# Three unused tensors that shift where the operands of the products begin in a partition of SBUF

## The chip, the cores and the metric

The kernel runs on one core of one Trainium2 chip. The metric is the device time of one execution in microseconds (us), as the median of several executions. The profile is that of one execution.

## What is computed

Three stages follow each other: attention with a block-wise causal mask over 4 batches of 8 heads (576 tokens, 64 numbers per head), a feed-forward layer over 2304 tokens (512 to 1024 to 512, with a softmax-weighted activation and a layer norm), and a mixture of 8 experts, of which each token takes one.

```python
# attention: q, k, v are (4, 8, 576, 64)
scores = scale * np.matmul(q, k.transpose(0, 1, 3, 2))
scores = np.where(block_i >= block_j, scores, -1e9)      # blocks of 64 tokens
attn = softmax(scores)
out = np.matmul(attn, v)
# feed-forward layer: x is (2304, 512), w_in (512, 1024), w_out (1024, 512)
h = x @ w_in
solu = h * softmax(h)
ln = (solu - mean) / np.sqrt(var + 1e-06) * g_ln
x = ln @ w_out
# experts: w1 (8, 512, 1024), w2 (8, 1024, 512)
e_idx = np.argmax(x @ w_gate, axis=1)
for e in range(8):
    h = np.maximum(x[mask] @ w1[e], 0.0)
    out[mask] = gate_w * eom * (h @ w2[e])
```

## The kernel before, in words

**Products.** Every product of 32-bit numbers is made from two parts: a number is split into a high part in TensorE's own reduced 32-bit type (`F32R`) and the remainder, the low part, in the same type. A product is then the sum of three: high by high, high by low, low by high. ScalarE and VectorE (in places GpSimd) make the parts. All these operands are 4 bytes per number. In a matmul of TensorE one operand is stationary: up to 128 columns of it are loaded into the array by an LDWEIGHTS, which the profile shows as engine PEld. The other one, the moving operand, streams through in up to 512 columns.

**Attention** (lines 51 to 541). Sixteen pairs of heads are worked through, two in a turn of the loop. Per pair TensorE makes the scores (L478, L479, L484, L485, up to 512 moving columns of `k_hi` or `k_lo` against `q_st`), adds the mask (L486, bf16), transposes the exponentials (L503), and multiplies them with the values (L512, 64 to 320 moving columns of `pt_hi` or `pt_lo` against 64 columns of `v_hi` or `v_lo`). L541 and L543 transpose the inverse sums.

**Feed-forward layer** (`solu_and_route`). Eighteen tiles of 128 tokens. Per tile: 24 matmuls of 512 moving columns in `up` (L1112), 8 transposes (L1121), 24 matmuls of 512 columns in `down` (L1132), and the small ones of the gate (L1141, L1147, L1154, L1155). The moving operands are the weights, which lie in `w2_hi` and `w2_lo`; the stationary ones lie in `w1_hi` and `w1_lo`, which are not yet used as weights here. That is why the profile names the operands `w_hi` and `w_lo`.

**Experts** (`experts`). A table says which tile of rows belongs to which expert. Twenty-one slots are worked through in this run. Per slot: 24 matmuls of 512 columns in `up` (L1485), 4 transposes of the rows of a later slot (L1455), 24 matmuls of 512 columns in `down` (L1517), and 8 transposes of the hidden numbers (L1500). The moving operands are slices of `w1_hi`, `w1_lo`, `w2_hi`, `w2_lo` whose half is picked by a register; the stationary ones are `moe_x_hi`, `moe_x_lo`, `moe_ht_hi`, `moe_ht_lo`.

**Where the buffers lie.** The allocator gives each tensor the next free address from the left end of a partition of SBUF (`sb`), or from the right end downwards (`right`), in steps of 32 bytes. The first tensor of the left side, `table`, takes 608 bytes of a partition; nearly every tensor behind it has a size that is a multiple of 128 bytes. `moe_x_row` is 8256 bytes, 64 over such a multiple. So the start of a tensor modulo 128 is set by the few odd sizes ahead of it. The order of the instructions on every engine is written by hand and doesn't depend on addresses.

Of the kernel before, what the change touches and what calls it, by code (L numbers as in the profile page):

```python
# [13 lines left out]
F32 = mybir.dt.float32  # L14
# [8 lines left out]
P = 128  # L23
# [1184 lines left out]
def experts(nc, w1, w2, w_raw, routed, out, table, const, exp_w):  # L1208
# [13 lines left out]
    with ExitStack() as ctx:  # L1222
        def sb(name, shape, dt):
            return ctx.enter_context(nc.sbuf_tensor("moe_" + name, shape, dt))
# [6 lines left out]


        x_row = sb("x_row", [P, UNROLL, ROW], F32)
        x_hi = sb("x_hi", [P, 2, D], F32R)
        x_lo = sb("x_lo", [P, 2, D], F32R)
        hid = sb("hid", [P, F], F32)
# [309 lines left out]
def program(nc, qT, kT, v, w_in, w_out, g_ln, w_gate, w1, w2, out):  # L1546
    routed = nc.dram_tensor("routed", (DUMP + P, ROW), F32, kind="Internal").ap()
    with ExitStack() as ctx:
        def sb(name, shape, dt):
            return ctx.enter_context(nc.sbuf_tensor(name, shape, dt))  # L1550

        def right(name, shape, dt):
            return ctx.enter_context(nc.sbuf_tensor(name, shape, dt, side="right"))

        table = sb("table", [1, 6, SLOTS], I32)
        const = {"ident": sb("ident", [P, P], F32)}
        exp_w = {n: right(n, [P, 2, FIRST_W1, CHUNK], F32R) for n in ("w2_hi", "w2_lo")}
        exp_w["raw_in"] = [ctx.enter_context(nc.semaphore(f"raw_in_{c}")) for c in range(CHUNKS)]
        exp_w["high"] = ctx.enter_context(nc.semaphore("w_high"))
        exp_w["low"] = ctx.enter_context(nc.semaphore("w_low"))  # L1560
        with ExitStack() as first:
            def sb1(name, shape, dt):
                return first.enter_context(nc.sbuf_tensor(name, shape, dt))

            xT = sb1("xT", [P, PAIRS * SEQ], F32)

            weights = [exp_w[n][:, half].rearrange("p c (a n) -> p (c a) n", a=2)
                       for half in (0, 1) for n in ("w2_hi", "w2_lo")]
            attention(nc, qT, kT, v, w_in, w_out, g_ln, xT, *weights, const)
            exp_w |= {n: right(n, [P, 2, FIRST_W1, CHUNK], F32R) for n in ("w1_hi", "w1_lo")}  # L1570
            w_raw = right("w_raw", [P, CHUNKS, CHUNK], F32)
            xT_tiles = xT[:, :].rearrange("p (c t) -> p c t", c=DC)
            solu_and_route(nc, w_gate, w1, w2, w_raw, routed, xT_tiles, *weights, table, const, exp_w)
        experts(nc, w1, w2, w_raw, routed, out, table, const, exp_w)
# [33 lines left out]
```

## Time and profile before

| | before |
|---|---|
| median of 3 executions | 819.12 us (818.87 to 819.96) |
| the profiled execution | 819.02 us |
| its span, first to last instruction | 817.2 us |
| TensorE busy | 734.1 us, 90% of the span |
| VectorE, ScalarE, GpSimd busy | 463.8, 382.5, 241.1 us |
| granted TensorE clock, mean | 0.967 of full speed |

Matmuls overlap: a row's duration runs from its start to a modelled end, by which time the next one has begun. For the rate at which matmuls follow each other, read the starts of successive rows, not the durations. The profile gives starts to 10 ns, so the distance is read over many rows.

### The profile page before, as it was taken

To read this page: it belongs to the slowest core of one execution; us is meant where nothing else is said; L and a number is where in the kernel's file an instruction comes from. 1 tells how busy PE (TensorE), PEld (TensorE's weight loads), DVE (VectorE), ACT (ScalarE), POOL (GpSimd) and SP (SyncE) were. 2 spreads that over 40 slices of the span, in tenths; PEclk is the share of its full clock that TensorE was granted. 3 is DMA by queue.
4 is the path that set the end of the run, shared out by engine and by line. 5 is a ranking of instruction groups with operands and counts; after the bars stand their busy time and mean duration, and the time that the engine had idled before them with its cause. 6 is when DMAs were issued, how large, how long until landed. Compare 5 with 4: busy or idle time off the path is not lost. (4 is left out here: it accounts for less than half of the span.)

```text
span 817.2 us, 15691 instructions
## 1 busy us (share of the span) xinstructions
PE 734.1 (90%) x4201; PEld 606.5 (74%) x4202; DVE 463.8 (57%) x1137; ACT 382.5 (47%) x822; POOL 241.1 (30%) x241
## 2 busy tenths in 40 slices
PE   3899999999987999999999986299999989999982
PEld 2787787778775788888888874278888878887871
DVE  3878788787854676757575762634431156253313
ACT  3778777888860232322323421244532265444335
POOL 0756666575734222222222251000100001011002
PEclk9999999999998999999999997599999999999996
DMA  6554636454300030000000030756261158171600
GB/s 157 119 144 105 154 89 155 105 141 119 95 9 16 1 116 27 21 17 26 13 26 13 27 116 27 232 187 242 89 209 40 39 184 298 32 252 52 227 34 9
DMA packets 33955, 80.97 MB, mean 99 GB/s; under 512 B 4784, under 2 KB 8880, under 8 KB 33904
## 3 DMA queue, kind: packets, MB, share of 16 engines
q1 hardware_dynamic: 29808, 69.58, 29.0%
q0 software_dynamic: 3520, 9.74, 3.1%
q10 hardware_dynamic: 576, 1.06, 0.4%
q8 instruction: 21, 0.34, 0.2%
q14 instruction: 30, 0.25, 0.1%
HBM read 68.51 MB, written 13.69 MB: 101 GB/s over the span
## 5 line engine op out<-in xcount | busy, mean ns | idle before, releaser
L1318 POOL DMA_INDIRECT out<-moe_y,moe_token x25 | 29.2, 1167 | 274.0 <-ACT moe_y L1347 273.5
L374 DVE TENSOR_REDUCE att_neg_max<-att_s_ps 128x1 f32<-128x512 f32 (+3 forms) x112 | 58.0, 542 | 42.2 <-PE att_s_ps L479 21.5
L1404 DVE TENSOR_TENSOR moe_ht_lo<-moe_ht_ps,moe_ht_hi 128x1024 fp32r<-128x1024 f32 x25 | 30.6, 1223 | 87.8 <-ACT moe_ht_hi L1341 87.8
L293 ACT CAST att_pt_hi<-att_t_ps 128x512 fp32r<-128x512 f32 (+2 forms) x128 | 58.0, 479 | 47.9 <-PE att_t_ps L503 42.3
L1485 PE MATMUL moe_h_ps<-w_hi,moe_x_hi 128*128 x168 | 69.0, 411 | 4.8 <-DVE moe_x_lo L1400 2.2
L1517 PE MATMUL moe_y_ps<-w_hi,moe_ht_hi 128*128 x168 | 68.2, 406 | 2.2 <-DVE moe_ht_lo L1404 2.2
L381 DVE TENSOR_TENSOR att_pt_lo<-att_t_ps,att_pt_hi 128x512 fp32r<-128x512 f32 (+2 forms) x128 | 66.7, 541 | 1.8 <-ACT att_pt_hi L293 1.4
L1485 PE MATMUL moe_h_ps<-w_lo,moe_x_hi 128*128 x168 | 67.1, 399 | 0.0
L1485 PE MATMUL moe_h_ps<-w_hi,moe_x_lo 128*128 x168 | 67.0, 399 | 0.0
L1517 PE MATMUL moe_y_ps<-w_hi,moe_ht_lo 128*128 x168 | 66.3, 395 | 0.0
L1517 PE MATMUL moe_y_ps<-w_lo,moe_ht_hi 128*128 x168 | 66.3, 395 | 0.0
L226 POOL TENSOR_TENSOR att_q_st<-att_q_raw,att_q_st 64x1152 fp32r<-64x1152 f32 x15 | 40.0, 2667 | 84.8 <-DVE att_q_st L386 84.8
L1415 DVE TENSOR_TENSOR w_lo<-w_raw,w_hi 128x1024 f32 x48 | 55.6, 1220 | 13.8 <-ACT w_hi L1358 13.0
L484 PE MATMUL att_s_ps<-att_k_hi,att_q_st 128*128 128x512 f32 (+3 forms) x128 | 51.7, 404 | 12.4 <-DVE att_k_lo L390 12.4
L1112 PE MATMUL ffn_h_ps<-w_hi 128*128 128x512 f32 x144 | 57.3, 398 | 3.9 <-POOL w_lo L742 3.9
L1132 PE MATMUL ffn_y_ps<-w_hi 128*128 128x512 f32 x144 | 60.5, 420 | 0.0
L1337 ACT ACTIVATE moe_hid<-moe_h_ps 128x1024 f32<-128x1024 f32 x25 | 25.7, 1028 | 73.2 <-PE moe_h_ps L1485 73.2
L791 POOL DMA_INDIRECT routed<-ffn_row,ffn_place_u x18 | 18.5, 1029 | 138.9 <-DVE ffn_place_u L971 138.9
L1132 PE MATMUL ffn_y_ps<-w_lo,w_hi 128*128 128x512 f32 x144 | 57.3, 398 | 0.0
L1132 PE MATMUL ffn_y_ps<-w_hi,w_lo 128*128 128x512 f32 x144 | 57.2, 397 | 0.0
L1112 PE MATMUL ffn_h_ps<-w_lo,w_hi 128*128 128x512 f32 x144 | 57.0, 396 | 0.0
L1112 PE MATMUL ffn_h_ps<-w_hi,w_lo 128*128 128x512 f32 x144 | 56.9, 395 | 0.0
(235 smaller groups left out, 1937.8 us busy)
## 6 DMA issues: line engine op xcount, KB each, us to landing
w_raw<-in_w SPq DMA_DIRECT2D x64, 512.0 KB, 5.6
att_k_raw<-in_kT SPq DMA_DIRECT2D x32, 288.0 KB, 4.5
att_q_raw<-in_qT SPq DMA_DIRECT2D x32, 288.0 KB, 4.3
moe_x_row<-routed SPq DMA_DIRECT2D x25, 258.0 KB, 3.2
att_v_raw<-in_v SPq DMA_DIRECT2D x32, 160.0 KB, 2.8
att_w_raw<-in_w_in SPq DMA_DIRECT2D x8, 256.0 KB, 4.1
att_w_raw<-in_w_out SPq DMA_DIRECT2D x8, 256.0 KB, 3.7
routed<-ffn_padding SPq DMA_DIRECT2D x4, 258.0 KB, 4.1
```

Source lines behind the costliest of these rows:

```text
L226: g.tensor_tensor(q_st[HD:P, b], q_raw[HD:P, :].rearrange("p (h s) -> p h s", h=2), q_st[HD:P, b].bitcast(F32), ALU.subtract).then_inc(q_s ...
L293: done = nc.scalar.copy(dst(pt_hi), src)
L374: done = v.tensor_reduce(neg_max[:, b, c:c + 1], score[u][:, c0:c0 + min(P * (i + 1), SEQ)], AX_X, ALU.max, negate=True)
L381: done = v.tensor_tensor(dst(pt_lo), src, dst(pt_hi).bitcast(F32), ALU.subtract)
L484: t.matmul(score[u][:, c0:c0 + w], lhs, k_hi[:, b, h, 0:w], start=True, stop=False)
L1112: done = t.matmul(h_ps[:, b, n * 512:(n + 1) * 512], xs[:, b, k, :], ws[:, 2 * k + n, :], start=(k == 0 and a == 0), stop=(k == DC - 1 and ...
L1132: done = t.matmul(y_ps[:, :], cs[:, b, k * P:(k + 1) * P], ws[:, k, :], start=(k == 0 and a == 0), stop=(k == FC - 1 and a == 2))
L1318: g.indirect_dma_start(out, bass.IndirectOffsetOnAxis(ap=token[:, k:k + 1], axis=0), y[:, k % 2], None, bounds_check=TOKENS - 1, oob_is_er ...
L1404: v.tensor_tensor(ht_lo[:, :], ht_ps[:, :], ht_hi[:, :].bitcast(F32), ALU.subtract).then_inc(ht_lo_ready, 1)
L1415: v.tensor_tensor(lo[:, bass.ds(1 - par, 1), k, :], w_raw[:, c, :], hi[:, bass.ds(1 - par, 1), k, :].bitcast(F32), ALU.subtract).then_inc( ...
L1485: done = t.matmul(h_ps[:, n * 512:(n + 1) * 512], xs[:, b, k * P:(k + 1) * P], ws[:, bass.ds(par, 1), k, n * 512:(n + 1) * 512], start=(k ...
L1517: done = t.matmul(y_ps[:, :], hs[:, k * P:(k + 1) * P], ws[:, bass.ds(par, 1), c, n * D:(n + 1) * D], start=(k == 0 and a == 0), stop=(k = ...
```

## The change

Three tensors that nothing reads or writes are allocated: `line_left`, 32 bytes of a partition, behind `table` on the left; `line_right`, 96 bytes, first on the right; and `moe_line_row`, 64 bytes, behind `moe_x_row`.

```diff
         x_row = sb("x_row", [P, UNROLL, ROW], F32)
+        sb("line_row", [P, 16], F32)
         x_hi = sb("x_hi", [P, 2, D], F32R)
...
         table = sb("table", [1, 6, SLOTS], I32)
+        sb("line_left", [P, 8], F32)
+        right("line_right", [P, 24], F32)
         const = {"ident": sb("ident", [P, P], F32)}
```

The two programs have the same instructions in the same order on each engine; only addresses differ. Start in a partition, in bytes modulo 128, read from the two built programs:

| operand | part | before | after |
|---|---|---|---|
| `k_hi`, `k_lo`, `pt_hi`, `pt_lo` | moving, attention | 96 | 0 |
| `q_st`, `v_hi`, `v_lo`, `prob_*` | stationary, attention | 96 | 0 |
| `w1_*`, `w2_*`, every slice that a product takes | moving in both layers, stationary in the feed-forward layer | 96 | 0 |
| `moe_x_hi`, `moe_x_lo`, `moe_ht_hi`, `moe_ht_lo`, `moe_hid` | stationary, experts | 32 | 0 |
| `ident` | moving, transposes | 96 | 0 |
| `moe_x_row`, its four rows in turn | stationary, L1455 | 96, 112, 0, 16 | 0, 16, 32, 48 |
| `ffn_row`, its two rows | stationary, L1141 | 96, 112 | 0, 16 |
| `mask_diag`, `half_sel`, `inv_wide` | L486, L541 | 32 | 64 |
| `ffn_wg`, its slices | moving, L1147, 16 columns | 0 or 64 | 32 or 96 |

## Rows read from the trace of the kernel before

**Rows 1.** The page: span, and busy time of each engine with its instructions.

```profile
span 817.2 us, 15691 instructions
PE 734.1 (90%) x4201; PEld 606.5 (74%) x4202; DVE 463.8 (57%) x1137; ACT 382.5 (47%) x822; POOL 241.1 (30%) x241
```

**Rows 2.** Busy time by stretch: attention, feed-forward, experts; two stretches inside the layers.

```profile
core 0: us, PE busy (x) PEld busy (x) DVE busy (x) ACT busy (x) POOL busy (x), PEclk, DMA share, GB/s
12.40:249.00 236.60, 216.19 (x1664) 183.00 (x1664) 180.03 (x384) 178.82 (x519) 138.07 (x129) 0.99 0.45 112
249.00:503.00 254.00, 246.45 (x1246) 203.28 (x1246) 158.14 (x524) 71.57 (x144) 71.24 (x77) 0.98 0.10 35
526.00:795.00 269.00, 261.87 (x1245) 213.12 (x1246) 103.22 (x140) 116.69 (x137) 24.26 (x20) 0.99 0.44 149
...
300.00:367.00 67.00, 67.00 (x354) 56.03 (x354) 44.03 (x150) 19.32 (x41) 16.61 (x15) 1.00 0.05 20
...
666.00:790.00 124.00, 123.11 (x586) 100.13 (x585) 50.94 (x67) 55.16 (x65) 11.24 (x9) 1.00 0.49 167
```

**Rows 3.** Waits of TensorE in the whole span: total, times, longest (the three named).

```profile
PE att_t_ps L541 <- POOL att_inv_wide L249: 8.4, 14, 0.6
PE att_o_hi L512 <- DVE att_pt_lo L381: 5.8, 16, 1.2
...
PE ffn_h_ps L1112 <- POOL w_lo L742: 3.9, 2, 3.3
```

**Rows 4.** The chain that ended last, experts: start, us, what.

```profile
592.95 0.44 PE moe_x_ps L1455 x4
593.39 5.59 PE moe_y_ps L1517 x24
598.98 0.87 PE moe_ht_ps L1500 x8
599.85 5.61 PE moe_h_ps L1485 x24
605.46 0.44 PE moe_x_ps L1455 x4
...
617.98 0.44 PE moe_x_ps L1455 x4
...
630.49 0.44 PE moe_x_ps L1455 x4
```

**Rows 5.** TensorE's instructions in time, experts: first and last of 23.

```profile
643.51 0.39 PE L1517 MATMUL moe_y_ps<-w_lo,moe_ht_hi 128*128 x1
...
648.64 0.39 PE L1517 MATMUL moe_y_ps<-w_hi,moe_ht_lo 128*128 x1
```

**Rows 6.** The same, feed-forward: first and last of 16; a group's beginning, first and last of 11.

```profile
464.42 0.39 PE L1132 MATMUL ffn_y_ps<-w_hi 128*128 128x512 f32 x1
...
467.82 0.39 PE L1112 MATMUL ffn_h_ps<-w_hi 128*128 128x512 f32 x1
...
499.98 0.39 PE L1132 MATMUL ffn_y_ps<-w_lo,w_hi 128*128 128x512 f32 x1
...
502.26 0.39 PE L1132 MATMUL ffn_y_ps<-w_hi,w_lo 128*128 128x512 f32 x1
```

**Rows 7.** Half clock: clock of that stretch (seventh column), first and last of 10 matmuls.

```profile
493.10:499.90 6.80, 6.80 (x21) 5.31 (x21) 1.83 (x15) 0.60 (x3) 0.00 (x0) 0.50 0.00 1
...
494.61 0.63 PE L1132 MATMUL ffn_y_ps<-w_lo,w_hi 128*128 128x512 f32 x1
...
498.45 0.63 PE L1132 MATMUL ffn_y_ps<-w_lo,w_hi 128*128 128x512 f32 x1
```

**Rows 8.** TensorE's instructions in time, attention: products of 128, 512 and 320 columns.

```profile
150.94 0.22 PE L512 MATMUL att_o_lo<-att_pt_hi,att_v_hi 128*64 128x128 f32 x1
...
151.12 0.62 PE L503 MATMUL att_t_ps<-ident,att_prob_C 128*128 128x128 f32 x4
...
151.81 0.39 PE L485 MATMUL att_s_ps<-att_k_lo,att_q_st 128*128 128x512 f32 x1
152.05 0.20 PE L486 MATMUL att_s_ps<-att_mask_diag,att_half_sel 128*128 128x64 bf16 x1
...
153.60 0.30 PE L512 MATMUL att_o_hi<-att_pt_lo,att_v_hi 128*64 128x320 f32 x1
...
154.33 0.60 PE L503 MATMUL att_t_ps<-ident,att_prob_L 128*128 128x128 f32 x4
```

## The prediction

> **What bounds the kernel now.** I began with the page's busy shares [rows 1]: TensorE works 734.1 of 817.2 us, and no other engine comes near it. That is an average, so the next view is busy time by stretch [rows 2]. In the feed-forward layer TensorE is busy 246.5 of 254.0 us, and the steady stretch from 300 to 367 is full, 67.00 of 67.00. In the experts it is 261.9 of 269.0, and 123.1 of 124 in the steady part. In attention it is 216.2 of 236.6, with short waits for GpSimd's and VectorE's results, of which the two largest groups are 8.4 and 5.8 us [rows 3]. The chain that ended last says the same of the experts: it runs through TensorE alone, 24 matmuls, 4 transposes, 24 matmuls, 8 transposes, with nothing between [rows 4]. So a nanosecond off every matmul in the two layers is a nanosecond off the time, and in attention most of one.
>
> The change moves no instruction and removes no wait. All that it can alter is how long an access takes, so the question is what distance there is between successive matmuls, and what part of it could be due to where the operands start. Durations don't tell this, since matmuls overlap; the starts do.
>
> - Experts: 22 distances from 643.51 to 648.64 are 5.13 us, 233.2 ns each [rows 5]. Whole groups of 24 take 5.59 to 5.61 us [rows 4], so this is the rule there.
> - Feed-forward layer: 15 distances from 464.42 to 467.82 are 3.40 us, 226.7 ns each. At the beginning of a group it is a little more: 10 distances from 499.98 to 502.26 are 2.28 us, 228 ns [rows 6]. I take 228 for this stage.
> - The same 512 columns at half the clock: 9 distances from 494.61 to 498.45 are 3.84 us, 426.7 ns [rows 7]. The granted clock is 0.50 there, which is 1.2 GHz, and 512 columns at 1.2 GHz are 426.7 ns. There is nothing on top. At full clock, 2.4 GHz, the same would be 213.3 ns.
>
> So at full clock a 512-column product pays 13 ns (feed-forward) to 20 ns (experts) over the bare columns, at half clock none. The products of attention show the same: 5 distances of 320-column products are 0.73 us, 146 ns against 133.3 bare, 12.7 over; 3 of 128 columns are 0.18 us, 60 ns against 53.3; one of 512 is 240 ns [rows 8]. The excess grows with the columns, about 0.04 ns each, so it belongs to the stream of the moving operand and isn't a fixed price of an instruction. In all of these the moving operand starts at 96 modulo 128. The two stages that differ, 227 and 233, differ in the stationary one's start, 96 against 32. That the excess has two levels, one for each combination of starts, is my main reason to think that starts matter.
>
> **The change part by part.** The three tensors cost no instruction and no time of their own. `line_left` and `line_right` take all moving operands from 96 to 0; `line_row` takes the experts' stationary ones from 32 to 0, which without it would stand at 64. The number of copies, their sizes and the DMA's sizes stay, and where a copy or a load lands 32 bytes off, work of TensorE covers it: VectorE and ScalarE together are busy under the span of every layer [rows 2].
>
> No product of the trace has a moving operand at 0, so the new distance has to be bounded. From below: 213.3 ns, half of the distance at half clock [rows 7]. From above there is no reason that excludes a loss; the nearest row is the slower of the two rhythms, 233.2 [rows 5]. If the excess is that of a stream which begins off a line and reads one piece too many per line, it goes wholly, and what stays is a fixed price per matmul. That price is under the 6.7 ns that a 128-column product has over its bare columns [rows 8]; I take 2.7, hence 216 ns, since that row holds an excess of the stream too, 128 times 0.04 or some 4 to 5 ns.
>
> The Trainium skill, page "TensorE: Matmul & The Clock Gate", section "Back-to-back issue gap", gives columns divided by 2.4 plus about 2.5 ns at full clock, 216 ns for 512 columns; by it this trace's 227 to 233 ns are too long, and at half clock the trace agrees.
>
> The sum, for a distance of 216 ns:
> - Experts: 21 slots by 48 is 1008 matmuls, 8 of them at half clock; 1000 by (233.2 − 216) ns is 17.2 us.
> - Feed-forward: 18 tiles by 48 is 864, 22 of them at half clock; 842 by (228 − 216) is 10.1 us.
> - Attention: 288 products of 320 columns by (146 − 136) is 2.9 us; those of 128 to 256 columns, 288 of them at 3 to 6 ns, 1.4 us; 128 score products of 512 columns by 17 to 24 ns, 2.2 to 3 us; shorter score products about 1 us. That is 8 us off TensorE, but here it waits for others in 8.6% of the stretch, and these waits grow when it is faster. I take 5.
> - The transposes: nothing. Four of them take 0.44 us in each of four successive slots [rows 4], though the rows that they read start at 96, 112, 0 and 16. Their pace is that of loading the stationary operand, 128 columns for each 128 that stream, and the start has no say in it.
>
> Together 32.3 us. The profiled execution took 819.02 us, next to the median of 819.12; 819.1 − 32.3 is 786.8. With 213.3 ns and the full 8 us of attention it would be 779; with 219 ns and 2 us in attention 793.
>
> What is late next where the matmuls shrink: in the layers nothing soon. In the experts ScalarE is busy 116.7 of 269.0 us and VectorE 103.2, in the feed-forward layer VectorE 158.1 of 254.0 [rows 2]; 24 matmuls that cover one step of theirs shrink by 0.4 us out of 5.6.
>
> **The rivals.**
> *Only equal starts count.* If what costs 6.5 ns more in the experts is that the two operands start 64 bytes apart modulo 128, the change gives the experts the rhythm of the feed-forward layer, and nothing else: 1000 by (233.2 − 226.7) is 6.5 us, 812.6. For it: feed-forward has both at 96 and the shorter distance. Against it: attention has both at 96 too, and its 512-column product shows 240 ns and its 320-column ones the larger excess [rows 8]; but its groups are short, and the feed-forward layer also begins its groups with longer distances [rows 6].
> *No effect.* The excess is the price of 4-byte numbers at full clock, and the experts' 6.5 ns come from the registers that pick their slices. The starts before are already multiples of 32 bytes. Then the time stays 819.1. For it: the transposes don't see their operand's start at all, even at 112 [rows 4]; at half clock the excess is nil with the same starts [rows 7], so a detour per line must hide there. It is a case also if the change doesn't do what it says; the built addresses speak against that, save for the small operands of the mask, the gate and the rows.
> The Trainium skill, page "SBUF — State Buffer", has lines of 16 bytes in SBUF (section "Specifications (TRN2)"); 96 and 32 are multiples of 16, so by that rule no stream reads a line more than it must, and the change gives nothing; no run here shows it yet.
> *Slower.* The 226.7 ns of the feed-forward layer are a rhythm into which the reads of the moving and of the stationary operand fall after the first matmuls of a group [rows 6]. If it is the offset of 96 that lets them, and at 0 both streams want the same part of memory at once, the feed-forward layer takes the experts' rhythm: 842 by (233.2 − 228) is 4.4 us, 823.5. It decides for a slower kernel once the mean distance over both layers is above the 231 ns of now.
>
> **How the numbers follow.** The full gain 0.38, equal starts only 0.20, no effect 0.27, slower 0.15. The predicted time is that of the first, 787. The range leaves out the slower case and the far lower end: 782 to 820.5. A measurement of this kernel can tell 0.2% (1.6 us) from no change. Faster by more 0.58 (the first two), within it 0.27, slower 0.15.
>
> **What would show it.** In the profile after, in the order of the steps: the distance of starts in a group of L1517 or L1485 and in the steady part of L1132 and L1112, 216 in both for the first case, 227 in both for the second, 233 and 227 for the third, 233 in both for the last. Groups of 24 in the chain would be 5.2 us rather than 5.6. The 320-column products of attention would follow each other at 136 ns rather than 146. At half clock the distance should stay 427, and four transposes of L1455 0.44 us. TensorE's waits in attention should grow by about 3 us. The forecast is wrong if the distance stays above 219 ns, and its reason is wrong if the two layers change by different rules than their starts.

## The result, and the profile after

| | before | after |
|---|---|---|
| median of 6 executions | 819.11 us (818.87 to 819.96) | 814.33 us (811.79 to 815.55) |
| ratio, 95% interval | | 0.9934 (0.9915 to 0.9952) |
| the profiled execution | 819.02 us | 811.79 us |
| its span | 817.2 us | 810.0 us |
| granted TensorE clock, mean | 0.967 | 0.972 |

The changed kernel is faster, by 0.66%, or 4.8 us at the medians. The forecast was 787.0: the direction holds, the size doesn't. 814.33 lies within the range of 782 to 820.5, but a gain of 32 us was forecast as the likeliest and 5 came.

The page of the changed kernel, span and busy times, to be set beside [rows 1]:

```profile
span 810.0 us, 15691 instructions
PE 725.5 (90%) x4201; PEld 602.6 (74%) x4202; DVE 463.6 (57%) x1137; ACT 382.1 (47%) x822; POOL 240.8 (30%) x241
```

Only TensorE's busy times moved, from 734.1 to 725.5 us for the products and from 606.5 to 602.6 us for the loads; the other engines are within half a microsecond of what they were. The view that tells why is the chain that ended last, in the experts (start, us, what), beside [rows 4]:

```profile
600.00 0.44 PE moe_x_ps L1456 x4
600.44 5.50 PE moe_y_ps L1518 x24
605.94 0.87 PE moe_ht_ps L1501 x8
606.82 5.46 PE moe_h_ps L1486 x24
612.28 0.44 PE moe_x_ps L1456 x4
612.71 5.50 PE moe_y_ps L1518 x24
```

Groups of 24 products took 5.59 to 5.61 us and now take 5.46 and 5.50. A slot takes 12.27 us where it took 12.51 (592.95 to 605.46 in [rows 4]); by 21 slots that is 5.0 us. The transposes kept their 0.44 and 0.87.

The starts of TensorE's instructions in the changed kernel (start, us, what), beside [rows 5] and [rows 6]: a group of the experts, then one of the feed-forward layer behind the gate's two small products.

```profile
645.07 0.39 PE L1486 MATMUL moe_h_ps<-w_lo,moe_x_hi 128*128 x1
...
648.70 0.39 PE L1486 MATMUL moe_h_ps<-w_hi,moe_x_lo 128*128 x1
```

```profile
315.93 0.40 PE L1132 MATMUL ffn_y_ps<-w_lo,w_hi 128*128 128x512 f32 x1
...
318.23 0.39 PE L1132 MATMUL ffn_y_ps<-w_hi,w_lo 128*128 128x512 f32 x1
```

From 645.07 to 648.70 there are 16 distances, 226.9 ns each, where the experts had 233.2. From 315.93 to 318.23 there are 10, 230 ns each. In the kernel before, the like place reads so:

```profile
317.03 0.40 PE L1132 MATMUL ffn_y_ps<-w_lo,w_hi 128*128 128x512 f32 x1
...
319.30 0.39 PE L1132 MATMUL ffn_y_ps<-w_hi,w_lo 128*128 128x512 f32 x1
```

That is 10 distances of 227 ns. So the feed-forward layer, whose operands also went from 96 to 0, gained nothing, and lost some 2 to 3 ns per product in one half of its groups. Averaged over all groups in the two traces (starts from the second product of a group on, at full clock), the distances are:

| | before | after |
|---|---|---|
| experts, first layer | 233.4 ns | 227.3 ns |
| experts, second layer | 233.2 ns | 228.7 ns |
| feed-forward, first layer | 226.8 ns | 226.8 ns |
| feed-forward, second layer | 228.8 ns | 230.5 ns |

504 products by 6.1 and 504 by 4.5 ns are 5.3 us; less 0.6 us (36 groups of the feed-forward layer's second product, 10 distances by 1.7 ns), some 4.7 us. The medians differ by 4.8 us, and are themselves uncertain by some 2 us (below). The profiled execution's 7.2 us have a second part. The stretches at half clock, busy times of these stretches in the kernel before and in the changed one (seventh column is the clock):

```profile
22.10:25.50 3.40, 3.40 (x17) 2.97 (x15) 3.40 (x7) 1.79 (x7) 3.13 (x3) 0.50 0.25 57
247.30:254.10 6.80, 5.05 (x12) 3.98 (x13) 0.58 (x2) 0.00 (x0) 6.10 (x21) 0.50 0.03 6
506.80:530.70 23.90, 5.47 (x16) 4.09 (x17) 16.28 (x74) 4.57 (x7) 0.96 (x1) 0.50 0.59 192
```

```profile
249.70:253.10 3.40, 3.40 (x10) 2.63 (x9) 0.00 (x0) 0.00 (x0) 3.33 (x18) 0.50 0.00 0
493.10:499.90 6.80, 6.02 (x29) 4.47 (x29) 2.24 (x19) 1.29 (x4) 0.96 (x1) 1.00 0.12 42
502.30:526.20 23.90, 4.71 (x15) 3.47 (x16) 16.19 (x79) 4.96 (x8) 0.96 (x1) 0.50 0.55 183
659.30:662.70 3.40, 3.40 (x9) 2.64 (x9) 3.03 (x3) 2.47 (x3) 0.00 (x0) 0.50 0.95 284
```

The stretch from 493.1 to 499.9, at 0.50 before [rows 7], is at full clock after; another of 3.4 us appears at 659.3. Where TensorE is busy all through, half the length of such a stretch is lost: 3.4 us given back at the one place, 1.7 lost at the other. Another 0.8 is given back around 250, where TensorE worked 5.05 us at half clock before and 3.40 after. With the 4.7 us of the distances that makes the 7.2. These stretches also differ between executions of one and the same program. Over all the executions made beside the experiments, the kernel before ran from 814.5 to 821.9 us, and the changed kernel from 811.4 to 816.5. So a median over rounds has an uncertainty of 2 us here, and the distance of starts in a trace, which repeats to 0.2 ns where a kernel was traced twice, is the better measure. I go by it below.

### The profile page after: what moved, and what is told of

It is laid out like the page before. It is cut to its first block and busy times, and to the rows that moved or that the text cites. A ratio compares the mean times of both kernels' runs of the same rounds, so it can differ in the third digit from the quotient of the medians.

```text
span 810.0 us, 15691 instructions
## 1 busy us (share of the span) xinstructions
PE 725.5 (90%) x4201; PEld 602.6 (74%) x4202; DVE 463.6 (57%) x1137; ACT 382.1 (47%) x822; POOL 240.8 (30%) x241
```

## The experiments

The first theory to test was the one that had priced the rival of 812.6: what counts is that both operands of a product start equally, modulo 128. Against it stood that a start at 0 is worth something (my forecast, in a weaker form), and, seen only when the addresses were laid side by side, that in the changed kernel the operands are equal modulo 512 as well.

**Equal modulo 128, nothing at 0.**

```diff
 # the kernel before
         x_row = sb("x_row", [P, UNROLL, ROW], F32)
+        sb("line_row", [P, 16], F32)
```

> Only one tensor of 64 bytes behind moe_x_row is added to the kernel before, so that in the experts both operands start at 96 modulo 128 (the moving one stays at 96, the stationary one goes from 32 to 96); nothing starts at 0. Theory 'equal starts' (what counts is that both operands of a product start at the same place modulo 128): the experts' distance falls from 233.3 to 227 ns, and the time by about 5 to 6 us, to 813 to 814, as in the changed kernel. Theory 'start of a line' (an operand that starts at 0 is read faster): nothing starts at 0, so 233.3 ns and 819. Theory 'equal modulo 512' (the changed kernel has the starts equal modulo 512 too, this one has not: 480 and 352): 233.3 ns and 819.

Measured: 819.63 us, ratio 0.9999 (0.9979 to 1.0019), distances 232.4 and 232.6 ns in the experts' two layers. Groups in its chain:

```profile
610.76 5.58 PE moe_h_ps L1486 x24
616.77 5.58 PE moe_y_ps L1518 x24
```

Equality modulo 128 isn't it. This run alone would have fitted a gain from starting at 0.

**Everything at 0 but the experts' stationary operands.**

```diff
 # the changed kernel
         x_row = sb("x_row", [P, UNROLL, ROW], F32)
-        sb("line_row", [P, 16], F32)
```

> The changed kernel without the tensor behind moe_x_row: everything starts at 0 modulo 128 but the experts' stationary operands, which start at 64. Equal starts: the experts keep 233 ns and the time about 818 to 819 (the feed-forward layer is as in the changed kernel). Start of a line: the moving operands start at 0, so the experts' distance falls to 227 or half the way, 230, and the time to 813 to 816.

Measured: 814.44 us, ratio 0.9942 (0.9923 to 0.9960), 229.2 and 229.0 ns. Groups in its chain:

```profile
607.18 5.51 PE moe_h_ps L1485 x24
613.12 5.50 PE moe_y_ps L1517 x24
```

That is 4.2 ns of the 6.1 gained in the first layer and 4.2 of the 4.5 in the second, without equal starts modulo 128. "Equal starts" is out; "start of a line" would fit this run, and the next ones test it.

**Stationary at 0, moving at 96.**

```diff
 # the kernel before
+        sb("line_row", [P, 24], F32)
```

> The kernel before with 96 bytes behind moe_x_row: in the experts the stationary operand starts at 0 and the moving one at 96 modulo 128. Equal starts: unequal, so the distance stays at 233 ns or goes to a level of its own, above 229; time 818 to 820. Start of a line, of the stationary operand alone: 227 ns and 813.

Measured: 820.34 us, ratio 1.0007 (0.9981 to 1.0033), 233.6 and 233.3 ns. A group in its chain:

```profile
612.23 5.61 PE moe_h_ps L1486 x24
```

A stationary operand that starts at 0 beside a moving one at 96 gives nothing.

**Starts modulo 128 as before, 128 bytes further.**

```diff
 # the kernel before
+        sb("line_row", [P, 32], F32)
```

> The kernel before with 128 bytes behind moe_x_row: all starts modulo 128 as before (96 moving, 32 stationary), only the addresses differ. Equal starts modulo 128: 233.3 ns, 819, no change. If the distance of the two operands in higher bits counts instead, something other than 233.3 comes out. It also tells how much a kernel with the same starts varies.

Measured: 816.61 us, ratio 0.9973 (0.9948 to 0.9999), 229.3 and 229.3 ns. Groups in its chain:

```profile
606.93 5.52 PE moe_h_ps L1486 x24
612.88 5.52 PE moe_y_ps L1518 x24
```

This is the run that turned the theory. Modulo 128 it is the kernel before, yet it has 229.3 ns for 233.3, the level of e2_no_row. What those two share is the distance from the stationary to the moving start: 64 modulo 256. In the kernel before it is 192, in e1_pad64 128, in the changed kernel 0. The new theory: that distance sets the level, modulo 256 or 512, and where either operand starts has no part in it.

**Distance 0, both at 96.**

```diff
 # the kernel before
+        sb("line_row", [P, 48], F32)
```

> The kernel before with 192 bytes behind moe_x_row: in the experts both operands start at 96 modulo 128 and both at 480 modulo 512; nothing starts at 0. Theory 'distance modulo 512' (what counts is how far apart the two operands start modulo 512, here 0, as in the changed kernel): 227 to 228 ns in the experts and some 5 us less than the kernel before. Theory 'starts at 0 modulo 128 count' in any form: 232 to 233 ns, since the starts modulo 128 are those of the run with 64 bytes, which had 232.5.

Measured: 814.04 us, ratio 0.9946 (0.9918 to 0.9975), 227.9 and 228.1 ns. Groups in its chain:

```profile
610.93 5.47 PE moe_h_ps L1486 x24
616.84 5.49 PE moe_y_ps L1518 x24
```

One tensor of 192 bytes does what the three of the change do, and both operands of its products start at 96 modulo 128, none at 0.

**The changed kernel again, on the same chip.**

> The changed kernel once more, beside the one with 192 bytes on the same chip. Distance modulo 512: both have 227 to 229 ns in the experts and times within 2 us of each other. If being at 0 modulo 128 is worth something beside, this one is faster by more than that. Its several executions also tell how far one kernel moves by stretches at half clock alone.

Measured: 813.30 us, ratio 0.9941 (0.9916 to 0.9966), 227.3 and 228.8 ns, as in its first trace (227.3 and 228.7). Starting at 0 adds nothing to a distance of 0.

**Distance 256.**

```diff
 # the kernel before
+        sb("line_row", [P, 112], F32)
```

> The kernel before with 448 bytes behind moe_x_row: the operands of the experts start 256 bytes apart modulo 512 (480 and 224), and equal modulo 256. If the pattern repeats after 256 bytes: 227 to 228 ns. If it repeats only after 512: a level of its own, 229 to 234.

Measured, one execution: 814.84 us, 227.7 and 228.0 ns. Groups in its chain:

```profile
609.99 5.47 PE moe_h_ps L1486 x24
615.90 5.50 PE moe_y_ps L1518 x24
```

A distance of 256 is as good as one of 0, so the pattern repeats after 256 bytes.

**The same distance spoiled elsewhere.**

```diff
 # the kernel with 192 bytes
+            right("gap", [P, 24], F32)
             exp_w |= {n: right(n, [P, 2, FIRST_W1, CHUNK], F32R) for n in ("w1_hi", "w1_lo")}
```

> The kernel with 192 bytes behind moe_x_row, and 96 bytes put between w2_lo and w1_hi. Modulo 256, the two operands of the feed-forward layer (moving in w2, stationary in w1) are then 96 apart in place of 0; in the experts' first layer (moving in w1) they are 160 apart, in the second (moving in w2) 0 as before. Theory 'distance modulo 256': the feed-forward layer slows down from 227 to 233 ns, which is some 4 to 5 us (842 distances by 5 to 6 ns); the experts' second layer keeps 228; the first goes to a level of its own. Theory 'only the experts, whose slices are picked by registers, have two levels': the feed-forward layer keeps 227 to 229.

Measured: 821.24 us, ratio to the kernel before 1.0034 (1.0007 to 1.0061). The feed-forward layer went from 226.7 to 233.5 ns in its first product and from 229.0 to 233.9 in its second; the experts' first layer, now at a distance of 160, to 234.1; their second, still at 0, kept 228.1. Starts of TensorE's instructions in the feed-forward layer, first and last of 10, and two groups of the experts from the chain:

```profile
470.73 0.39 PE L1112 MATMUL ffn_h_ps<-w_hi 128*128 128x512 f32 x1
...
472.83 0.39 PE L1112 MATMUL ffn_h_ps<-w_hi 128*128 128x512 f32 x1
```

```profile
614.36 5.62 PE moe_h_ps L1486 x24
620.41 5.45 PE moe_y_ps L1518 x24
```

The 9 distances are 2.10 us, 233.3 ns each. The effect is not one of the experts, nor of slices picked by registers: the feed-forward layer has fixed addresses. The other runs made the experts faster; this one makes the feed-forward layer slower, by 6.8 and 4.9 ns per product, which makes it the strongest of the runs. By the distances that is some 4.7 us in the feed-forward layer (432 products by 6.8 ns, 36 groups of 10 distances by 4.9 ns) and 3.1 us in the experts' first layer (504 by 6.2), together 7.8; the medians of this kernel and of the one with 192 bytes differ by 7.2.

The same trace shows what becomes of it at half clock. The feed-forward layer, 96 apart, begins in such a stretch: its busy times and clock, then the first and last of 10 products.

```profile
249.70:254.30 4.60, 4.60 (x12) 3.55 (x11) 0.00 (x0) 0.00 (x0) 4.18 (x21) 0.50 0.00 0
```

```profile
250.04 0.63 PE L1112 MATMUL ffn_h_ps<-w_hi,w_lo 128*128 128x512 f32 x1
...
253.88 0.63 PE L1112 MATMUL ffn_h_ps<-w_hi,w_lo 128*128 128x512 f32 x1
```

These 9 distances are 3.84 us, 426.7 ns each, exactly as at a distance of 0 in [rows 7]. The experts show 426.7 ns at half clock too, at 192 in the kernel before and at 0 in the changed one. So the two levels exist at full clock only.

**Two more distances, 32 and 224.**

```diff
 # the kernel before: 160 bytes, and 224 bytes
+        sb("line_row", [P, 40], F32)
+        sb("line_row", [P, 56], F32)
```

> The kernel before with 160 bytes behind moe_x_row: in the experts the operands start 32 bytes apart modulo 256. Distance modulo 256: a level between those of 0 (227 to 229) and of 64 (229), or, if every odd multiple of 32 is bad, as 96 is, 232 to 234. Starts modulo 128: the stationary operand starts at 64, the moving one at 96.

> The kernel before with 224 bytes behind moe_x_row: in the experts the stationary operand starts at 0 modulo 128 and 32 bytes behind the moving one modulo 256 (a distance of 224). If the size of the distance counts and not its sign: the same as with 160 bytes. If the sign counts: another level.

Measured, one execution each: 820.55 and 820.13 us; 233.3 and 233.1 ns, 232.9 and 233.2 ns. A group in the chain of each:

```profile
601.54 5.61 PE moe_h_ps L1486 x24
```

```profile
612.08 5.59 PE moe_h_ps L1486 x24
```

There is no level in between: 32 bytes off in either direction already cost the whole, though 64 bytes on one side cost less than 2 ns. The map of distances, moving start less stationary start modulo 256, from 11 traces:

| distance | ns per 512-column product, the two layers of the experts | kernels |
|---|---|---|
| 0 | 227.3 / 228.7, 227.9 / 228.1, 227.7 / 228.0 | changed, 192 bytes, 448 bytes |
| 32 | 233.3 / 233.1 | 160 bytes |
| 64 | 229.2 / 229.0, 229.3 / 229.3 | changed less line_row, 128 bytes |
| 96 | 233.6 / 233.3 | 96 bytes |
| 128 | 232.4 / 232.6 | 64 bytes |
| 160 | 234.1 (first layer) | apart |
| 192 | 233.4 / 233.2 | before |
| 224 | 232.9 / 233.2 | 224 bytes |

The second layer of e9_apart, at 0, has 228.1 ns. Two pairs of rows have the same distance at different starts of both operands (changed and 192 bytes; changed less line_row and 128 bytes), and their levels agree within 1 ns.

**Fewer columns to load.** What is left over the bare 213.3 ns at distance 0, some 14 ns, was the larger part of the forecast gain, so I looked for its origin. This kernel loads only 32 columns of the stationary operand for 22 of 24 products of the experts' second layer.

```diff
 # the changed kernel; leaves out three quarters of these products
+                            m = P if (k, a) in ((0, 0), (FC - 1, 2)) else 32
-                            done = t.matmul(y_ps[:, :], hs[:, k * P:(k + 1) * P],
+                            done = t.matmul(y_ps[0:m, :], hs[:, k * P:k * P + m],
```

> The changed kernel, but 22 of the 24 products of a group in the experts' second layer load 32 columns of the stationary operand in place of 128, and write 32 of the 128 rows of the result, so that three quarters of these products are left out; the moving operand, 512 columns from 0 modulo 128, is unchanged. Theory 'loading gets in the way' (the excess over 213 ns is that of reads for the stationary operand among those of the moving one): the distance in these groups falls from 228 to about 216 to 219. Theory 'price of the stream' (4-byte numbers at full clock cost it whatever is loaded): 227 or so.

Measured, one execution: 815.33 us, and 231.5 ns in these groups against 228.7 with 128 columns; the other layer kept 227.8. The load's own row fell from 0.19 to 0.11 us. Starts in one group, first and last of 23:

```profile
613.78 0.40 PE L1519 MATMUL moe_y_ps<-w_lo,moe_ht_hi 128*32 x1
...
618.88 0.40 PE L1519 MATMUL moe_y_ps<-w_hi,moe_ht_lo 128*128 x1
```

22 distances in 5.10 us, 231.8 ns. A quarter of the columns to load makes it slower, not faster, so "loading gets in the way" fails: the amount that is loaded isn't what the excess is made of. Why it got slower stays open, since this kernel also writes fewer rows of the result, 32 for 128.

**Two bytes per number.**

```diff
 # the changed kernel; the main lines of the edit
-        x_hi = sb("x_hi", [P, 2, D], F32R)          # x_lo, ht_hi, ht_lo alike
+        x_hi = sb("x_hi", [P, 2, D], BF16)
...
-            exp_w |= {n: right(n, [P, 2, FIRST_W1, CHUNK], F32R) for n in ("w1_hi", "w1_lo")}
+            exp_w |= {n: right(n, [P, 2, FIRST_W1, CHUNK], BF16) for n in ("w1_hi", "w1_lo")}
...
+        w2_hi, w2_lo = (sb(n, [P, 2, FIRST_W1, CHUNK], BF16) for n in ("w2_hi", "w2_lo"))
```

The feed-forward layer keeps its F32R operands; for that, its stationary ones get buffers of their own, and the experts' `w2_hi` and `w2_lo` lie on the left, behind 192 unused bytes.

> The changed kernel, with all high and low parts of the experts' operands in bf16 in place of F32R (2 bytes per number in both operands, the same number of products, of columns and of loads; the sum of three products is then less exact). Operands start equal modulo 256. Theory 'price of the stream' (4-byte numbers at full clock cost 13 to 20 ns per 512 columns): the distance in the experts falls from 228 to 214 to 217 ns, which is 1000 by 12 ns, 12 us. The first matmul of a group, now 316 ns after the transposes, is also closer if loading takes less: 42 groups by up to 90 ns, 4 us. Together 12 to 16 us less than the changed kernel, 798 to 802. If the excess has another origin, 227 to 229 remain and only the groups' beginnings change.

Measured: 801.71 us, ratio to the kernel before 0.9784 (0.9739 to 0.9828), distances 215.8 ns in both layers. Starts in one group, first and last of 24; two loads of the stationary operand; and a group in the chain:

```profile
611.60 0.38 PE L1519 MATMUL moe_y_ps<-moe_w_hi,moe_ht_hi 128*128 x1
...
616.57 0.38 PE L1519 MATMUL moe_y_ps<-moe_w_hi,moe_ht_lo 128*128 x1
```

```profile
612.04 0.10 PEld L1519 LDWEIGHTS moe_y_ps<-moe_w_hi,moe_ht_hi 128*128 128x128 bf16 x1
612.25 0.10 PEld L1519 LDWEIGHTS moe_y_ps<-moe_w_lo,moe_ht_hi 128*128 128x128 bf16 x1
```

```profile
611.77 5.18 PE moe_y_ps L1519 x24
```

23 distances in 4.97 us are 216.1 ns, and 5.18 us for 24 are 215.8. The excess is gone but for 2.5 ns. Of the forecast 12 to 16 us came 12. The run changes the type in both operands at once, and with it the load's own time (0.19 to 0.10 us). It shows that the excess goes with F32R operands, but doesn't part the size of a number from its type, nor the stream from the load. The 4 us for the beginnings of groups didn't come: the first distance did fall, from 317 to 216 ns, but the distance ahead of it rose at the same time, from 28 to 109 ns, and 5.18 and 5.46 us are 24 even distances each. Together the two went from 345 to 325 ns, of which 11 are the shorter products: a long first distance mostly made up for the short one ahead of it.

**Two bytes per number, distance 160.**

```diff
 # the kernel with bf16 parts: the stationary operands 96 bytes further
-        sb("line_row", [P, 16], F32)
+        sb("line_row", [P, 40], F32)
-        sb("line_w2", [P, 48], F32)
+        sb("line_w2", [P, 24], F32)
```

> The kernel with the experts' parts in bf16, with the stationary operands of the experts moved by 96 bytes, so that both layers have a distance of 160 modulo 256, which cost most with 4 bytes per number (234.1 against 227.3 ns). Theory 'one origin' (levels and excess are both the price of a 4-byte stream, which has no time to spare): 215.8 ns stay, and the time stays within 2 us of the run with equal starts. Theory 'two origins' (the distance costs by itself): 216 goes to 220 to 222, and 5 to 7 us are added.

Measured: 801.05 us, ratio 0.9780 (0.9752 to 0.9807), 215.8 ns in both layers. Groups in its chain:

```profile
625.41 5.18 PE moe_h_ps L1487 x24
658.75 5.18 PE moe_y_ps L1519 x24
```

With 2 bytes per number the distance of the operands has no effect, at the value that cost most with 4. Levels and excess have two conditions in common: both need the 4-byte F32R operands, and both need full clock. That they have one origin is likely, but isn't shown by that.

**Attention put apart.**

```diff
 # the changed kernel
+        sb("gap_k", [P, 24], F32)
         k_hi = sb("k_hi", [P, 2, 2, SEQ], F32R)
...
+        sb("gap_pt", [P, 24], F32)
         pt_hi = sb("pt_hi", [P, 2, PT], F32R)
```

> The changed kernel with 96 bytes put between q_st and k_hi, and 96 between prob_M1 and pt_hi, so that the two operands of the score products and of the value products are 96 apart modulo 256 where they were 0 apart before and after the change. Theory 'attention was equal already': the distance of the 320-column products goes from 146 to about 150 ns, that of the 512-column ones from 232 by some 3 ns, and attention becomes 1 to 3 us longer. Theory 'short groups don't feel it': 146 stays and attention stays at 236.5 us.

Measured: 813.72 us, ratio 0.9936 (0.9915 to 0.9957). One instruction that occurs once per pair, its second and its last but one occurrence, in the changed kernel and in this one:

```profile
54.23 0.27 PE L543 MATMUL att_s_ps<-ident,att_row_inv 128*128 128x128 f32 x1
...
237.10 0.27 PE L543 MATMUL att_s_ps<-ident,att_row_inv 128*128 128x128 f32 x1
```

```profile
55.83 0.27 PE L545 MATMUL att_s_ps<-ident,att_row_inv 128*128 128x128 f32 x1
...
239.13 0.27 PE L545 MATMUL att_s_ps<-ident,att_row_inv 128*128 128x128 f32 x1
```

From the second to the last but one are 13 pairs, which take 182.87 us and 183.30 us: 0.03 us more per pair, 0.5 us in all. The averages of the distances say the same. Products of 320 columns went from 145.3 to 147.0 ns, a pair's first score product of 512 columns from 316.6 to 320.7, its second stayed at 232 (median). Attention's operands were at a distance of 0 modulo 256 before and after, which is why the change gave it nothing. Putting them 96 apart does cost something, so "short groups don't feel it" fails, but less than the 4 ns per product and the 1 to 3 us of "attention was equal already". Why the products of attention lose less than those of the layers was not tried. The first L545 of this trace comes at 41.7 us where the changed kernel's first L543 comes at 40.1; a stretch at half clock from 23.0 to 29.8, which the changed kernel's trace doesn't have, lies ahead of it. So the time per pair is the one to compare.

## Why the prediction was right or wrong

**What bounds the kernel: right.** TensorE sets the time in both layers, and the nanoseconds per product came through to the end: 5.0 us of 21 slots in the chain, 4.8 in the medians. Nothing else got late in their place.

**No instruction, no DMA, no other engine: right.** Busy times of the others stayed, and the four transposes took 0.44 us at row starts of 0, 16, 32 and 48 as at 96, 112, 0 and 16.

**That the two levels, 227 and 233 ns, come from the starts: right**, and it was the best of the argument. e9_apart moved the feed-forward layer from the one to the other by an address.

**Which starts: wrong.** The step that failed is "If the excess is that of a stream which begins off a line and reads one piece too many per line, it goes wholly, and what stays is a fixed price per matmul." The stream now begins at 0, and it kept 226.8 ns in the feed-forward layer's first product, went to 230.5 in its second, and has 227.3 and 228.7 in the experts, for the 216 of the sum. All three terms of the sum that rest on it failed by size: 17.2 us for the experts were 5.3, 10.1 for the feed-forward layer were −0.6, and 5 for attention were 0, with 14.07 us per pair before and after. The row that should have held me back was there: between experts and feed-forward layer the moving operand's start was the same and only the stationary one's differed, so the rows spoke for a relation of the two and not for the moving start, of which they held one value alone. I had put the weight on the excess being proportional to columns, about 0.04 ns each. Where the operands are at a distance of 0 it isn't. In the kernel before, products of attention (L512, those that follow a product of their own kind) are on average 58.8, 88.2, 118.7 and 145.0 ns apart for 128, 192, 256 and 320 columns. That is 5.5, 8.2, 12.0 and 11.7 over the bare columns, and the 512 columns of the feed-forward layer's first product are 13.5 over. The 0.04 ns comes out only if attention's 320 columns at a distance of 0 are set beside the experts' 512 at 192. The condition of the excess is another one: with bf16 operands it is 215.8 ns, so the 216 that I had expected of the alignment came by way of the numbers' type. "No product of the trace has a moving operand at 0" was not quite so either: some slices of `ffn_wg` had, in products of 16 columns, which tell nothing of 512. And the 793 at 219 ns is miscounted: 14.2, 7.6 and 2 us make 23.8, hence 795.3.

By the Trainium skill, page "TensorE: Matmul & The Clock Gate", section "Back-to-back issue gap", columns divided by 2.4 plus about 2.5 ns make 216 ns for 512 columns at full clock. The products of 2-byte numbers agree with that formula at 215.8; those of 4-byte numbers don't, at 226.8 to 234.1.

**The rivals.** "Only equal starts count" named 812.6 and a distance of 227 in the experts with no gain elsewhere; that is nearly what came, within 2 us of the median. But its rule, equality modulo 128, is wrong: e1_pad64 has it and gains nothing. The distance must be 0 modulo 256, with 64 not far behind. The change happened to bring 192 to 0, so that the number came out near by luck. It got 0.20 where the rows would have borne more. "No effect" is out as a whole, and with it that registers make the difference. Its other half, that the excess is the price of 4-byte numbers at full clock, agrees with e12_short, as far as that run parts it from the type. "Slower" described a mechanism that exists, an unlucky pairing of addresses that gives the feed-forward layer 233.5 and 233.9 ns, some 4.7 us by the distances of e9_apart where the rival had 4.4; it isn't this change that brings it about.
By the Trainium skill, page "SBUF — State Buffer", section "Specifications (TRN2)", a line has 16 bytes, and all starts here are multiples of it. The traces have levels 6 ns apart among such starts, so for F32R operands at full clock it isn't enough that both start at a multiple of a line.

**What stays open.** Why 256 bytes, and why 64 is nearly as good as 0 while 32, 128 and 192 are not, no run here settles; the runs show the pattern, not the circuit behind it. Nor was it tried which of the two operands has to be F32R, or whether it is the size of 4 bytes or the type that counts. The same distance of 0 gives 226.8 ns in the feed-forward layer's first product and 227.3 to 228.8 in the experts, which isn't explained. The feed-forward layer's second product has 229.9 to 230.5 ns in the seven traces with `line_left`, and 228.7 to 229.2 in the eight with the left side unshifted (e9_apart aside); `line_left` also moves the gate's small bf16 operands by 32 bytes, and which of the shifted tensors does it wasn't tried alone.

## What to carry to other kernels

When products of F32R numbers bound a kernel at full clock, read the distance of their starts in the trace, and compare it between stages; if it differs with the same shapes, look at the two operands' addresses against each other, modulo 256, before looking at either alone, and give them a distance of 0 by one small unused tensor. Test such a rule with a kernel that has the relation without the property one believes in (here equal starts at 96), and with one that spoils it elsewhere. The larger part, 12 us of the 17 between the kernel before and the best one, lay in the type of the numbers: high and low parts in bf16 brought the products to 215.8 ns with no care for addresses, at the cost of a less exact sum.

## What the runs showed of the hardware that I had not expected

- At full clock a 512-column product of F32R numbers follows the one before it after 226.8 to 234.1 ns, depending on the distance modulo 256 between its two operands' starts in a partition; at half clock after 426.7 ns whatever the distance (0 in [rows 7], 96 in e9_apart, 192 in the experts of the kernel before); in bf16 at full clock after 215.8 ns whatever the distance (0 and 160 were run).
- Loading 32 columns of the stationary operand in place of 128 made the distance 2.8 ns longer (231.5 for 228.7), in a kernel that also wrote 32 rows of the result for 128.
- The load of 128 columns of bf16 shows as 0.10 us, that of F32R as 0.19.
- In the experts the first product of a group starts 28 ns after the last transpose and 317 ns before the second product, and yet 24 products take 24 even distances in the chain: a long distance at a group's beginning needn't be a loss.
